# One chip core, linear attention and two expert layers: the norm factor's high and low part in one operand, and the engines' work in attention in another order

**Profile.** How to read it: one execution, slowest core, us unless ns; L and a number is a source line. 1 busy time by engine, 2 the same in 40 slices (tenths; PEclk the granted TensorE clock), 3 DMA queues, 4 the chain that set the end, 5 groups by cost and what they waited for, 6 DMA issues and landing times.

```text
span 1662.5 us, 26804 instructions
## 1 busy us (share of the span) xinstructions
PE 1623.5 (98%) x10392; PEld 1541.8 (93%) x10392; DVE 1220.9 (73%) x1469; ACT 834.9 (50%) x1315; POOL 184.8 (11%) x185
## 2 busy tenths in 40 slices
PE   7999999999999999999999999999999899999999
PEld 5778999999999999999999999999998788888887
DVE  5768888886688754777777676776765887888876
ACT  7765555554455543444444453554553544444443
POOL 7654222220122000000000000000000000000000
PEclk9999999999999999999999999999999999999999
DMA  8994688879687557553333754433449744444442
GB/s 291 309 329 163 226 290 300 289 269 353 229 302 292 184 184 257 210 221 137 135 131 135 280 224 143 148 119 129 143 176 331 254 132 130 127 127 127 128 131 81
DMA packets 189757, 339.40 MB, mean 204 GB/s; under 512 B 14528, under 2 KB 132288, under 8 KB 189632
## 3 DMA queue, kind: packets, MB, share of 16 engines
q1 hardware_dynamic: 183520, 320.92, 55.3%
q10 hardware_dynamic: 6112, 16.78, 2.8%
HBM read 191.89 MB, written 145.75 MB: 203 GB/s over the span
## 4 chain that ended last, share of the span: by engine, by line
PE 74%; DVE 6%; DMA 4%; ACT 4%; issue 3%; SPq 1%; POOL 0%; ACTq 0%; DVEq 0%; POOLq 0%
PE pair L915 38%; PE pair L948 16%; PE pair L979 14%; PE pair L981 7%; DMA u_elu<-e 3%; DVE e L1599 1%; DVE s L1468 1%; ACT e L1236 1%; DVE ring L1392 1%; ACT e L1302 1%; DMA raw<-u_elu 1%; ACT e L1295 1%; DMA weight_items<-out_w 0%; DMA weight_items<-out_x 0%; ACT s L1257 0%
## 5 line engine op out<-in xcount | busy, mean ns | idle before, releaser
L915 PE MATMUL pair<-ring,wreg 128*128 128x384 f32 x5040 | 881.8, 335 | 11.0 <-ACT s L1257 2.3
L915 PEld LDWEIGHTS pair<-ring,wreg 128*128 128x128 f32 x5040 | 873.0, 188 | 18.9 <-ACT s L1257 4.2
L979 PE MATMUL pair<-wreg,ring 128*128 128x512 f32 x1008 | 357.6, 400 | 2.9 <-ACT s L1317 1.9
L1468 DVE TENSOR_TENSOR s<-s,pair 128x768 f32<-128x768 f32 (+1 forms) x216 | 190.6, 882 | 132.9 <-PE pair L915 102.2
L981 PE MATMUL pair<-wreg,ring 128*128 128x256 f32 x1008 | 283.7, 281 | 0.0
L948 PE MATMUL pair<-ring,wreg 128*128 128x384 f32 x1512 | 262.2, 334 | 0.0
L948 PEld LDWEIGHTS pair<-ring,wreg 128*128 128x128 f32 x1512 | 262.1, 188 | 0.0
L979 PEld LDWEIGHTS pair<-wreg,ring 128*128 128x128 f32 x1008 | 190.1, 189 | 50.7 <-ACT s L1317 2.2
L1392 DVE TENSOR_TENSOR ring<-raw,ring 128x1024 fp32r<-128x1024 f32 (+1 forms) x162 | 180.4, 1132 | 73.1 <-ACT ring L1112 57.9
L981 PEld LDWEIGHTS pair<-wreg,ring 128*128 128x128 f32 x1008 | 191.2, 190 | 0.0
L1236 ACT ACTIVATE e<-e 128x768 f32<-128x768 f32 x72 | 61.0, 847 | 179.4 <-DVE e L1599 179.4
(11 more groups left out here) (113 smaller groups left out, 1583.7 us busy)
## 6 DMA issues: line engine op xcount, KB each, us to landing
wreg<-weight_items SPq DMA_DIRECT2D x70, 512.0 KB, 6.6
raw<-u_elu SPq DMA_DIRECT2D x34, 1024.0 KB, 7.0
u_gated<-ub SPq DMA_DIRECT2D x144, 192.0 KB, 3.1
weight_items<-out_w SPq DMA_DIRECT2D x50, 512.0 KB, 4.9
weight_items<-out_x SPq DMA_DIRECT2D x48, 512.0 KB, 5.0
x_raw<-x_attention SPq DMA_DIRECT2D x48, 384.0 KB, 5.3
wreg<-weight_items ACTq DMA_DIRECT2D x28, 512.0 KB, 7.4
raw_k<-u_gated SPq DMA_DIRECT2D x6, 2304.0 KB, 8.3
```

Of the source, the lines that this page charges most:

```text
L915: mm = pe.matmul(dst[:, g, 0:NT], w[:, a, cols], ring[:, slot, b, kt, :], start=(i in STARTS and kt == a == b == 0), stop=(kt == 1 and a = ...
L979: pe.matmul(dst[:, 0, :], s[:, 0, 2 * c + kt, :], w[:, :, cols], start=(i in STARTS and c == kt == 0), stop=False, skip_group_check=True)
L1468: dve.tensor_tensor(acc, acc, pp, ALU.add).then_inc(s_comb, 1)
```

**Timings so far.**

| | before |
|---|---|
| time, median of 3 runs | 1661.48 us (1658.79 to 1665.53) |
| the profiled execution, its own time | 1664.77 us |
| its span, first to last instruction | 1662.5 us |
| mean granted TensorE clock | 0.996 |
| busy: PE, DVE, ACT, POOL | 1623.5, 1220.9, 834.9, 184.8 us |
| PE matmul busy, share of the span | 98% |
| idle of PE between 400 and 1640 us | 12.2 us |
| DMA moved | 339.40 MB |

**Reference program.**

```python
def _attn_ref(q, k, v, g_norm):            # (8, 8, 576, 64) each
    kv = np.einsum('bhsd,bhse->bhde', k, v)
    out = np.einsum('bhsd,bhde->bhse', q, kv)
    rms = np.sqrt(np.mean(out * out, axis=-1, keepdims=True) + 1e-06)
    return (out / rms * g_norm).astype(np.float32)

def _moe_ref(x, w_gate, w_val, w_out):     # x (4608, 512), w (512, 1536) twice, (1536, 512)
    gate = 1.0 / (1.0 + np.exp(-(x @ w_gate)))
    val = x @ w_val
    return (gate * val @ w_out).astype(np.float32)

def _moe2_ref(x, w_in, w_out):             # w (512, 2048), (2048, 512)
    h = x @ w_in
    g = np.where(h > 0.0, h, 1.0 * (np.exp(np.minimum(h, 0.0)) - 1.0))
    return (g @ w_out).astype(np.float32)
```

**Patch.**

1. One operand `r_both` takes the place of r_hi and r_lo. The matrix that sums the squares has its ones in two sets of columns, 0 and 32 up, so that the means (and square roots and reciprocals) stand twice, in rows 0 to 15 and 32 to 47. ACT writes the rounded value in all rows, POOL then overwrites rows 32 to 47 with the rest, and the spreading matrix has ones for both sets of rows: one matmul a half adds high and low part. POOL writes three more constants.
2. In attention, the pairs' loads are issued ahead of weight chunk 0, chunk 1 at step 4, and the first loads of x three steps earlier; EARLY begins at step 3 (ACT) and 4 (DVE) instead of ahead of step 0; POOL's sums are spread over steps; on DVE the reciprocal comes one step later, right behind the kv copies, and the weight splits stand ahead of the low squares and the norm products.
3. In every elu unit ACT copies P6 ahead of the first exponential; in the last one the fourth fill moves behind the copy of P5. The first out unit's copy of P1 comes ahead of the last exponential, and the buffers e0_3 and e1_3 are moved by 512 bytes, off the place of its target s1_4; two combines and sums of the units at that border move by one place.

```diff
-                 ("r_hi", [P, 2, ODD], F32R, 42 * KIB),
-                 ("r_lo", [P, 2, ODD], F32R, 44 * KIB + 512),
+                 ("r_both", [P, 2, ODD], F32R, 42 * KIB),
...
-                ("e0_3", [P, 2, NT], F32, 88 * KIB + 512),
-                ("e1_3", [P, 2, NT], F32, 91 * KIB + 512),
+                ("e0_3", [P, 2, NT], F32, 89 * KIB),
+                ("e1_3", [P, 2, NT], F32, 92 * KIB),
...
+            for p in range(QR):
+                load_pair(p)
+            load_chunk(0)
             sp.dma_start(g_col[0:D, :], g_norm.rearrange("(d a) -> d a", a=1)).then_inc(s_g, 16)
             sp.dma_start(g_col[D:P, :], g_norm.rearrange("(d a) -> d a", a=1)).then_inc(s_g, 16)
-            load_chunk(0)
-            for p in range(QR):
-                load_pair(p)
-            load_chunk(1)
-            X_PIECE = {18: 0, 20: 1, 22: 2, 24: 3}
+            X_PIECE = {15: 0, 17: 1, 19: 2, 21: 3}
             for p in range(PAIRS + LB):
                 step(p)
...
             for h in range(2):
-                pool.memset(sum_f[h * D:(h + 1) * D, :, h:h + 1], 1.0 / D).then_inc(s_const, 1)
-                pool.wait_ge(s_const, 7 + h)
-
-            pool.affine_select(out=spread_f[:, :, :, :], in_=spread_f[:, :, :, :], compare_op=ALU.not_equal, fill=1.0,
-                               base=0, pattern=[[-2, H], [-1, 2], [0, D]], channel_multiplier=1).then_inc(s_const, 1)
-            pool.wait_ge(s_const, CONSTANTS)
+                for m, first in enumerate((0, LOW_ROWS)):
+                    pool.memset(sum_f[h * D:(h + 1) * D, :, first + h:first + h + 1], 1.0 / D).then_inc(s_const, 1)
+                    pool.wait_ge(s_const, 7 + 2 * h + m)
+            for m, first in enumerate((0, LOW_ROWS)):
+                pool.affine_select(out=spread_f[:, :, :, :], in_=spread_f[:, :, :, :], compare_op=ALU.not_equal,
+                                   fill=1.0, base=-first, pattern=[[-2, H], [-1, 2], [0, D]],
...
                     pool.wait_ge(s_rhi, b + 1)
-                    pool.tensor_tensor(r_lo[:, b % 2, :], rinv[:, :], r_hi[:, b % 2, :].bitcast(F32),
+                    low = slice(LOW_ROWS, LOW_ROWS + 2 * H)
+                    pool.wait_ge(s_sqlo[1], min(p - LO + 1, PAIRS))
+                    pool.tensor_tensor(r_both[low, b % 2, :], rinv[low, :], r_both[low, b % 2, :].bitcast(F32),
                                        ALU.subtract).then_inc(s_rlo, 1)
-
-            weight_sums(0)
+                    pool.wait_ge(s_rlo, b + 1)
+
+            SUM_PART = {3: (0, 0), 4: (0, 1), 5: (0, 2), 7: (0, 3), 9: (1, 0), 11: (1, 1), 12: (1, 2), 16: (1, 3)}
             for p in range(PAIRS + LM + 2):
                 step(p)
-                if 4 <= p < 7:
-                    weight_sums(1, (p - 4,))
-                if p == 9:
-                    weight_sums(1, (3,))
+                if p in SUM_PART:
+                    c, part = SUM_PART[p]
...
-                        pe.matmul(RB[c][:, 0:WIDTH[c]], w, r_hi[:, b2, 0:WIDTH[c]], start=True, stop=False)
-                        pe.matmul(RB[c][:, 0:WIDTH[c]], w, r_lo[:, b2, 0:WIDTH[c]], start=False, stop=True).then_inc(
-                            s_rb, 1)
+                        pe.matmul(RB[c][:, 0:WIDTH[c]], w, r_both[:, b2, 0:WIDTH[c]], start=True,
+                                  stop=True).then_inc(s_rb, 1)
...
-                    act.activation(r_hi[:, b % 2, :], rinv[:, :], ACT.Copy).then_inc(s_rhi, 1)
+                    act.activation(r_both[:, b % 2, :], rinv[:, :], ACT.Copy).then_inc(s_rhi, 1)
...
-                if j == UNITS3 - 1:
-                    copy_p6()
+                copy_p6()
                 exp(n, 0, e0)
                 fill3(n, 2)
-                if j < UNITS3 - 1:
-                    copy_p6()
-                fill3(n, 3)
+                if n < FIRST4 - 1:
+                    fill3(n, 3)
                 act.wait_ge(s_prod, prod(n, P5))
                 act.wait_ge(s_st[1], 16 * (n - 1))
                 act.activation(part["22"][:, :, :], PB[:, :, 0:NT], ACT.Copy).then_inc(s_snap, 1)
                 if last:
                     load_out_items(BUF3[j], (P5,))
+                if n == FIRST4 - 1:
+                    fill3(n, 3)
                 fill3(n, 4)
                 exp(n, 1, e1)
                 fill3(n, 5)
...
+            def copy_out_p1(n):
+
+                act.wait_ge(s_prod, prod(n, P1))
+                act.activation(s1_4[:, :, :], wide(PA[n % 2]), ACT.Copy).then_inc(s_snap, 1)
+
             def out_unit(n):
 
                 vis = n - FIRST4
@@ -1309,15 +1319,15 @@
                         act.wait_ge(s_prod, prod(n - 1, P4))
                         act.wait_ge(s_st[3], out_stored(n - 1))
                         act.activation(c21_4[:, :, :], wide(PA[(n - 1) % 2]), ACT.Copy).then_inc(s_c21[3], 1)
-                    if i - 1 == P1:
-                        act.wait_ge(s_prod, prod(n, P1))
+                    if i - 1 == P1 and vis > 0:
                         act.wait_ge(s_st[0], out_stored(n))
+                        copy_out_p1(n)
+                    if i - 1 == P6:
+                        act.wait_ge(s_prod, prod(n, P6))
                         if vis == 0:
                             act.wait_ge(s_e, comb(n - 1 - FIRST3, "12"))
-                        act.activation(s1_4[:, :, :], wide(PA[n % 2]), ACT.Copy).then_inc(s_snap, 1)
-                    if i - 1 == P6:
-                        act.wait_ge(s_prod, prod(n, P6))
-                        act.wait_ge(s_st[2], out_stored(n))
+                        else:
+                            act.wait_ge(s_st[2], out_stored(n))
                         act.activation(s2_4[:, :, :], wide(PA[n % 2]), ACT.Copy).then_inc(s_snap, 1)
...
-            split_weight(0, P1)
-            split_weight(0, P2)
-            EARLY = {0: (0, P6), 1: (0, P5), 2: (0, P7), 3: (0, P3), 4: (0, P4), 6: (1, P1), 7: (1, P2), 9: (1, P6),
-                     11: (1, P5), 13: (1, P7), 15: (1, P3), 17: (1, P4)}
+            EARLY = dict(zip((3, 4, 6, 7, 8, 10, 11, 12, 14, 15, 16, 18, 19, 20), EARLY_ITEMS))
...
+            copy_out_p1(FIRST4)
...
+                if valid(p, LM + 1) and ends_batch(p - LM - 1):
+                    b = (p - LM - 1) // NP
+                    dve.wait_ge(s_rms, b + 1)
+                    wait_count(dve, s_rlo, b)
+                    dve.reciprocal(rinv[:, :], rms[:, :]).then_inc(s_rinv, 1)
+                if p in EARLY:
+                    split_weight(*EARLY[p])
+                if p in SUM_AT:
+                    sum_x(1, 0, SUMS[SUM_AT.index(p)])
+                if p < PAIRS:
+                    for i in X_ITEMS.get(p, ()):
+                        split_x1(0, i)
                 if valid(p, LO):
                     low_squares(dve, p - LO, 0)
                 if valid(p, LB):
                     n = p - LB
+                    if n == 0:
+                        dve.wait_ge(s_g, 32)
                     for c in range(2):
                         dve.wait_ge(s_rb, 2 * n + c + 1)
                         x = o[:, n % RING, strips_of(c)]
                         dve.scalar_tensor_tensor(out=x, in0=x, scalar=g_col[:, 0:1], in1=RB[c][:, 0:WIDTH[c]],
                                                  op0=ALU.mult, op1=ALU.mult).then_inc(s_x, 1)
-                if valid(p, LM) and ends_batch(p - LM):
-                    b = (p - LM) // NP
-                    dve.wait_ge(s_rms, b + 1)
-                    wait_count(dve, s_rlo, b)
-                    dve.reciprocal(rinv[:, :], rms[:, :]).then_inc(s_rinv, 1)
+                if p >= PAIRS:
+                    for i in X_ITEMS.get(p, ()):
+                        split_x1(0, i)
 
             def low(dst, src, hi):
                 dve.tensor_tensor(dst, src, hi.bitcast(F32), ALU.subtract).then_inc(s_lo, 1)
...
-                    if i == 3:
+                    if i == 4:
                         sum_u2(0, "S1")
-                    if i == 4:
                         sum_u2(0, "S4")
                 if j == 1 and vis + 1 < NS and i in (0, 2, 3, 5):
...
-                    if i - 1 == P7:
+                    if i - 1 == (P7 if vis > 0 else P5):
...
-            dve.wait_ge(s_g, 32)
-            split_weight(0, P1)
-            split_weight(0, P2)
-            EARLY = {0: (0, P6), 1: (0, P5), 2: (0, P7), 3: (0, P3), 4: (0, P4), 6: (1, P1), 7: (1, P2), 9: (1, P6),
-                     11: (1, P5), 13: (1, P7), 15: (1, P3), 17: (1, P4)}
+            EARLY = dict(zip((4, 5, 7, 8, 9, 11, 12, 13, 15, 16, 17, 19, 20, 21), EARLY_ITEMS))
+            SUM_AT = (23, 24, 25, 27)
+            X_ITEMS = {PAIRS - 4: (P1,), PAIRS - 3: (P2,), PAIRS: (P6,), PAIRS + 1: (P5,), PAIRS + 2: (P7,),
+                       PAIRS + 3: (P3,), PAIRS + 4: (P4,)}
             for p in range(PAIRS + LB):
```

**Effect.** The edit saved 0.92% of the run time.

| | before | changed |
|---|---|---|
| time, median | 1661.53 us (1658.79 to 1665.53, 4 runs) | 1647.52 us (1646.02 to 1652.62, 4 runs) |
| ratio of the times, 95% interval | | 0.9908 (0.9890 to 0.9927) |
| span of the profiled execution | 1662.5 us | 1650.8 us |
| busy: PE, DVE, ACT, POOL | 1623.5, 1220.9, 834.9, 184.8 us | 1620.2, 1216.8, 838.8, 184.0 us |

The kernel became 0.92% faster (0.73 to 1.10%), 15.3 us by the ratio. 1648 was forecast. The profiled execution of the changed kernel took 1652.62 us, the longest of its four runs, so its trace shows less of the gain (11.7 us of span) than the times do.

What follows compares the result with a forecast made beforehand. TensorE was taken as the bounding engine in attention, 18.84 us busy of a 20 us slice. The terms 8.6 + 4 + 2 - 4 + 3 = 13.6 us off 1661.5 gave 1648 us, between 1638 and 1658.

Steps and rivals of the forecast that it cites:

- four terms: Whole kernel: 8.6 us for removed matmuls, 4 + 2 for the reorder, less 4, plus 3 at the end of elu.
- Two matmuls fewer a pair: Attention, TensorE: the L878 matmuls for the norm factor's low part go, 0.27 us a pair, 8.6 us for 32 pairs.
- The reorder: Attention: kv copies ahead of the reciprocal return 4 us of TensorE's 7.7 us waits; earlier pair loads return 2 us.
- 2 us at the start: Start of attention: pairs load first and splits come later, but two more POOL constant writes hold ACT; 2 us back.
- 4 us were taken off: Attention: a faster TensorE meets fairly full DVE, ACT and loads; minus 4 us, leaving attention 10 to 11 us.
- 3 us were counted: End of elu: earlier P6 and P1 copies remove waits; 3 us counted, since exp moves back by one copy.
- 1.9 us at the border: End of elu: the early P1 copy can remove the 1.9 us wait for L1317.
- the discount: End of elu: only 3 us counted for the removable P6 and P1 waits, since exp moves back by one copy.
- the fear that the later exponential gives half of it back: End of elu: exp moves back by one copy, so only 3 us were counted.
- The strongest other side: Loads or DVE's order set attention's pace, later splits lengthen the hand-over; time stays at 1660; within 0.5% had chance 0.25.

**Why the prediction was right, and where its terms were not.**

The forecast was 1648 us from four terms, and the kernel took 1647.5 us. What made it faster is three changes of about equal worth, each timed alone against the kernel before: the norm factor in one operand, ratio 0.9969 (0.9955 to 0.9983), 5.2 us; the new order of attention, 0.9971 (0.9956 to 0.9987), 4.8 us; and the earlier copy of P6 in the elu units, 0.9964 (0.9949 to 0.9980), 6.0 us. They sum to 16.0 us; the whole change gave 15.3 us (ratio 0.9908, 0.9890 to 0.9927). No single one is the main cause. The one operand was not timed on top of the new order, so each share is what that part gives to the kernel before.

- Two matmuls fewer a pair were put at 0.27 us a pair, 8.6 us for 32 pairs. The size per pair was right: undisturbed pairs went from 3.54 to 3.27 us. The step that failed is to multiply it by all pairs: 5.2 us were measured. Of four pairs before, one waited for DVE behind a reciprocal and took 4.9 us, and it took 4.8 to 4.9 us with the one operand too. Under the new order six steps, from the 10th to the 16th pair, took 23.4 us with two matmuls and 23.5 us with one. Where the removed work did count in full is behind attention: the stretch from the first gated to the first mid matmul took 534.2 to 535.7 us in the four traces with two matmuls and 531.5 to 533.3 us in the four with one, a difference of the means of 2.3 us; the norm matmuls of the last six pairs stand between the first gated products, 6 x 0.27 = 1.6 us. Another 0.4 us lies outside the span.
- A second part of the missing 3.4 us may be the clock, which the prediction did not have. The mean granted clock was 0.9968 in the ten runs with the one operand alone and 0.9988 in the 25 runs of the kernel before beside them; over all kernels it was 0.9961 to 0.9973 with the one operand and 0.9980 to 0.9993 with two. The difference of 0.002 is worth up to 3.3 us (an estimate, 0.002 of 1659 us, if TensorE were the limit throughout). In the traces it fell to its lower level behind waits of TensorE, of 2.1 us at 112 us with the one operand alone and of 2.9 us at 114 us with the attention order put back, but in the changed kernel at 97.7 us behind waits of 0.4 us and less. No run separates the clock from the waits.
- The reorder was to return 4 us of waits for the kv copies and 2 us at the start; 4.8 us were measured. The cause was named wrongly: with only the reciprocal moved behind the kv copies the kernel stayed as it was (1.0002, 0.9985 to 1.0018), because TensorE then waited for the low part of the factor instead. It is the order as a whole, with splits and sums spread over 18 steps and the loads of the pairs first, that pays. In one trace the start gave 3.2 us of it (the first matmul on the squares at 14.36 us, not 17.58), but together with the one operand, whose further constants delay the start, only 0.2 us (17.34). How the rest divides was not tried.
- From these terms 4 us were taken off, since a faster TensorE would meet engines that are nearly full. That was right as a mechanism and near in size: 14.6 us less 4 is 10.6, and the two parts alone gave 5.2 + 4.8 = 10.0 us. In the changed kernel TensorE waits 4.4 us for POOL's low squares and 3.1 us for its low part of the norm factor, and six steps in a row take 3.9 us, not 3.27. Weight splits fall into these, but other steps with a split took 3.27 us, so the split alone does not make a step long. DVE's part of a split takes 0.69 us at least and 1.50 us at most in that trace. The Trainium skill, GPSIMD Engine Reference, section 1 (Specifications), states that this engine's memory interfaces are shared with VectorE and contend with DVE instructions that have two inputs in SBUF. The trace agrees: the four splits of 0.69 us met no operation of POOL or only a squaring, and of the six that overlapped one of POOL's weight sums five took 1.23 to 1.50 us and one 0.86. No run isolated it.
- At the end of elu 3 us were counted, from 2.3 us of waits for the copy of P6, a like amount in the odd units, and 1.9 us at the border. The copy of P6 alone gave 6.0 us. The elu stage took 363.8 us in the mean of four traces with the late copy and 357.4 us in four with the early one. The term was mis-sized at the discount: the fear that the later exponential gives half of it back had no row behind it. The waits themselves were nearly right: the list named 13 of the 18 moved copies, 0.3 us each and 4.2 us in all, and 18 x 0.32 is 5.8 us. The border gave nothing that shows: the removed wait of 1.9 us was followed by others in the out units (4.7 us in place of 2.9), and these took 361.7 us from the first to the last matmul, against 360.5.
- The strongest other side, that removed matmuls turn into waits and the time stays, happened in part: the six steps above show it.

That the forecast came within 0.5 us is partly luck. Against the three parts timed alone it had 3.4 us too much for the one operand and 1.2 us too much for the reorder, which the 4 us taken off made good, and 3.0 us too little for the elu units; by the ratio the gain was 15.3 us and not 13.6.

**What to carry to other kernels.**

A per-item saving on the pacing engine counts only in the items where that engine sets the pace: list the distances of the items first, and multiply by the undisturbed ones alone. Before two traces are compared by stage, look for stretches of lower granted clock in each; here two of 3.4 us stood in one trace and none in the other of the same attention code, and their first gated matmuls were 3.0 us apart. Moving one operation off a stall may only change the wait's name; follow its result to the next reader before counting the gain. For short waits that recur, compare whole periods (unit to unit) with and without the operation in front, since the list of waits shows only part of them.

**What was not expected of the hardware.**

POOL's subtraction of the low part took 0.86 us on 16 rows of 320 columns, and also 0.86 us on 128 rows: fewer rows made it no cheaper.

The granted clock that a profile prints for the start of a kernel need not be a reading. In the changed kernel 33 small matmuls of a pair took 2.07 us at 11.06 us, where the window shows 1.00; they took 2.08 us at 98.82 us, inside a stretch that reads 0.50, and 1.20 us elsewhere:

```profile
11.06 2.07 PE L843 MATMUL pair<-qkv 64*64 64x64 f32 x33
...
98.82 2.08 PE L843 MATMUL pair<-qkv 64*64 64x64 f32 x33
```

The trace holds no clock record ahead of 15.8 us in this kernel and of 12.2 us in the one before, and the next such group behind that point is fast in both. So the start most likely ran at the lower level.
